# Second expert layer of two token pairs as seven block products, with rounded weight parts read back from DRAM

**Trace summary.** How to read it: one execution, slowest core, us unless ns; L and a number is a source line. 1 busy time by engine, 2 the same in 40 slices (tenths; PEclk the granted TensorE clock), 3 DMA queues, 4 the chain that set the end, 5 groups by cost and what they waited for, 6 DMA issues and landing times.

```text
span 1822.2 us, 27341 instructions
## 1 busy us (share of the span) xinstructions
PE 1811.9 (99%) x10158; PEld 1587.9 (87%) x10158; DVE 1040.0 (57%) x1752; ACT 817.8 (45%) x1400; POOL 1033.2 (57%) x731
## 2 busy tenths in 40 slices
PE   8999999999999999999999999999999999999999
PEld 4688788888999999999999999999999999999998
DVE  9877778577555355556545554555455545554553
ACT  9777788434343333343334433333333333333331
POOL 0233236867666566657675666666666666656661
PEclk9999999999999999999999999999999999999999
DMA  7676662121122122222111111111122111112110
GB/s 250 196 196 163 157 167 64 64 76 50 67 70 70 70 70 69 70 70 104 70 70 70 70 66 60 63 67 70 70 104 70 70 70 70 70 70 70 70 47 35
DMA packets 51043, 157.78 MB, mean 87 GB/s; under 512 B 14320, under 2 KB 22896, under 8 KB 36592
## 3 DMA queue, kind: packets, MB, share of 16 engines
q1 hardware_dynamic: 50784, 156.14, 26.7%
q10 hardware_dynamic: 144, 0.09, 0.0%
HBM read 140.88 MB, written 15.34 MB: 86 GB/s over the span
## 4 chain that ended last, share of the span: by engine, by line
PE 96%; POOL 0%; ACT 0%; DVE 0%; issue 0%; POOLq 0%
PE banks L771 14%; PE banks L772 14%; PE banks L770 14%; PE banks L736 13%; PE banks L740 13%; PE banks L738 13%; PE banks L654 5%; PE banks L620 4%; PE banks L599 2%; PE banks L600 2%; PE banks L569 0%; PE banks L669 0%; PE banks L625 0%; PE banks L612 0%; PE banks L570 0%; PE banks L788 0%
## 5 line engine op out<-in xcount | busy, mean ns | idle before, releaser
L1470 POOL TENSOR_TENSOR w_lo<-stage,w_hi 128x1024 fp32r<-128x1024 f32 (+1 forms) x288 | 648.4, 2267 | 510.0 <-ACT w_hi L976 509.3
L772 PE MATMUL banks<-w_hi,h_lo 128*128 128x512 f32 x1152 | 450.1, 391 | 0.0
L771 PE MATMUL banks<-w_lo,h_hi 128*128 128x512 f32 x1152 | 449.9, 391 | 0.0
L770 PE MATMUL banks<-w_hi,h_hi 128*128 128x512 f32 x1152 | 449.0, 390 | 0.0
L1345 DVE SCALAR_TENSOR_TENSOR h_lo<-corner,h_hi 128x384 fp32r<-128x384 f32 x384 | 409.2, 1093 | 0.0
L1241 DVE TENSOR_TENSOR u<-p_copy,banks 128x384 f32<-128x384 f32 x96 | 53.2, 554 | 490.2 <-PE banks L740 490.2
L1028 ACT ACTIVATE h_hi<-corner 128x384 fp32r<-128x384 f32 x384 | 196.4, 526 | 271.9 <-DVE corner L1339 268.9
L736 PE MATMUL banks<-x_hi,w_hi 128*128 128x384 f32 x896 | 300.9, 336 | 0.0
L740 PE MATMUL banks<-x_hi,w_lo 128*128 128x384 f32 x896 | 300.2, 335 | 0.0
L976 ACT ACTIVATE w_hi<-stage 128x1024 fp32r<-128x1024 f32 (+1 forms) x288 | 271.5, 973 | 8.7 <-POOL stage L1464 8.7
L1002 ACT ACTIVATE p_copy<-banks 128x384 f32<-128x384 f32 x96 | 47.4, 493 | 490.7 <-PE banks L740 490.7
(11 more groups left out here) (153 smaller groups left out, 2485.5 us busy)
## 6 DMA issues: line engine op xcount, KB each, us to landing
stage<-in_expert_w SPq DMA_DIRECT2D x96, 1024.0 KB, 4.8
raw<-in_qk SPq DMA_DIRECT2D x32, 576.0 KB, 6.8
bias_scratch<-bias_out SPq DMA_DIRECT2D x36, 288.0 KB, 2.9
bias<-bias_scratch SPq DMA_DIRECT2D x16, 288.0 KB, 3.6
bias<-bias_scratch SPq DMA_DIRECT2D x16, 256.0 KB, 5.0
v_main<-in_v SPq DMA_DIRECT2D x16, 256.0 KB, 2.8
bias<-in_last SPq DMA_DIRECT2D x16, 256.0 KB, 2.8
out<-total SPq DMA_DIRECT2D x4, 768.0 KB, 4.0
```

Source lines behind the costliest of these rows:

```text
L770: pe.matmul(dst, h_hi[:, g % 2, f, tokens], hi[:, f], start=fp == 0 and f == 0, stop=False)
L771: pe.matmul(dst, h_hi[:, g % 2, f, tokens], lo[:, f], start=False, stop=False)
L772: mm = pe.matmul(dst, h_lo[:, g % 2, f, tokens], hi[:, f], start=False, stop=fp == FPAIRS - 1 and f == 1)
L1470: pool.tensor_tensor(lo, of, hi.bitcast(F32), ALU.subtract).then_inc(w_split, 1)
```

**Timings so far.**

| | us |
|---|---|
| median of 3 runs (lowest to highest) | 1824.04 (1824.02 to 1824.42) |
| span of the profiled execution | 1822.2 |
| TensorE matmul busy | 1811.9 (99%) |
| VectorE busy | 1040.0 (57%) |
| GpSimd busy | 1033.2 (57%) |
| ScalarE busy | 817.8 (45%) |
| bytes moved by DMA | 157.78 MB, mean 87 GB/s |

**Task.**

```python
for e in range(E):                      # E = 8, F = 1024, D = 512, N = 2304
    h = np.maximum(x @ w1[e], 0.0)      # [N, D] @ [D, F]
    ye = h @ w2[e]                      # [N, F] @ [F, D]
    out += P[:, e:e + 1] * ye           # P: a weight of each token for each expert
```

**Modification.** The first token pair keeps the old scheme. During it, the high and low parts of all first-layer weights and of seven block combinations of the second-layer weights are stored in DRAM; VectorE forms the four sums of second-layer blocks and ScalarE and VectorE split them. The token weights are turned and stored as well. For the other two token pairs (16 slots of one expert and one pair, 28 beats each) all parts are loaded from DRAM, 256 KB for each first-layer product and 1 MB for each second-layer product. The second layer takes 7 block products instead of 8, each of 24 matmuls of 384 columns: the weights are stationary and the hidden layer streams, so the output is transposed, and is turned on the host. Since the sum over experts now runs over the products before they are combined, the token's weight is multiplied into the hidden layer. A beat on TensorE is one first-layer product and 6 matmuls of the second layer of the slot before. GpSimd has no weights to prepare in these two pairs.

```diff
-ALL = TILE_PAIRS * PERIODS
+LATE_PAIRS = TILE_PAIRS - 1
+SLOTS = LATE_PAIRS * E
+LATE = SLOTS * FPAIRS
 PRODUCTS = ((0, 0, True), (4, 1, True), (1, 0, False), (5, 1, False), (3, 0, True), (2, 1, True), (6, 0, False))
 NP = len(PRODUCTS)
-IN_ADVANCE = {1: {11: 0, 13: 1}, 2: {9: 0, 10: 1, 11: 2, 13: 3, 14: 4, 15: 5}}
...
+P1, P5, P2, P6, P3, P7, P4 = range(NP)
+WEIGHT_OF = (0, 3, 1, 4, 6, 5, 2)
+BEATS = NP * FPAIRS
+LAG = 2
+FACTORS = ("b11", "t1", "t3", "b22", "t2", "b21", "t4")
+TOTAL_OF = (P1, P5, P7, P3, P6, P2, P4)
+SECOND_OF = (0, 3, 5, 6, 4, 1, 2)
+RING = 3
...
+        w1_dram = nc.dram_tensor("w1_parts", [PERIODS, NP, P, 2 * BLOCK], F32, kind="Internal").ap()
+        w2_dram = nc.dram_tensor("w2_parts", [E, NP, P, FPAIRS, 2 * BLOCK], F32, kind="Internal").ap()
+        weight_dram = nc.dram_tensor("token_weights", [E * TOK, P], F32, kind="Internal").ap()
...
+            def store_first(g):
+
+                sp.dma_start(w1_dram[g].rearrange("k p d -> p k d"),
+                             w1[g % 2][:].rearrange("p k h f -> p k (h f)").bitcast(F32)).then_inc(w1_stored[g % 2], 16)
+
+            def store_second(g):
+
+                for w, (f, half) in enumerate(((0, 0), (1, 0), (1, 1))):
+                    sp.dma_start(w2_dram[g // FPAIRS, w, :, g % FPAIRS, :].rearrange("p (h d) -> p h d", h=2),
+                                 w2[g % 3][:, f, :, BLOCK * half:BLOCK * half + BLOCK].bitcast(F32)).then_inc(w2_stored[g % 3], 16)
+
+            def store_sums(g):
+
+                sp.wait_ge(s_split, g)
+                g = g % PERIODS
+                for half, part in enumerate((w2_sums_hi, w2_sums_lo)):
+                    sp.dma_start(w2_dram[g // FPAIRS, 3:NP, :, g % FPAIRS, BLOCK * half:BLOCK * half + BLOCK].rearrange(
+                        "s p d -> p s d"), part[:].bitcast(F32)).then_inc(s_stored, 16)
...
+            def load_late_first(period, c):
+
+                w = WEIGHT_OF[c]
+                if period < 2:
+                    sp.wait_ge(product_done, NP * (PERIODS - 2 + period) + [k[0] for k in PRODUCTS].index(w) + 1)
+                    sp.wait_ge(w1_stored[period], 16 * (PERIODS // 2))
+                else:
+                    sp.wait_ge(done[c], period - 1)
+                sp.dma_start(w1[period % 2][:, w].rearrange("p h f -> p (h f)").bitcast(F32),
+                             w1_dram[period % PERIODS, w]).then_inc(late_w1_in[period % 2][c], 16)
+
+            def load_late_second(q):
+
+                if q < RING:
+                    sp.wait_ge(y_done, TJ * E)
+                    if q == 0:
+                        for i in range(3):
+                            sp.wait_ge(w2_stored[i], 48 * len(range(i, PERIODS, 3)))
+                        sp.wait_ge(s_stored, 32 * PERIODS)
+                else:
+                    sp.wait_ge(l2_done, q - RING + 1)
+                sp.dma_start(ring_slot(q).rearrange("p f h d -> p (f h d)").bitcast(F32),
+                             w2_dram[q // NP % E, SECOND_OF[q % NP]].rearrange("p f d -> p (f d)")
+                             ).then_inc(late_w2_in[q % RING], 16)
...
+            for g in range(PERIODS):
+                if g + 2 <= PERIODS:
+                    sp.wait_ge(w_split, NW * (g + 1))
+                    if g > 0:
+                        sp.wait_ge(s_summed, SUMS * g)
+                    if g + 2 < PERIODS:
+                        load_weights(g + 2)
+                    else:
+                        sp.dma_start(stage[:, 0, 4 * BLOCK:RAW], expert_w[0, :, 4 * BLOCK:RAW]).then_inc(w_in[0], 16)
+                sp.wait_ge(w_split, NW * (g + 1))
+                if g == 0:
+                    store_first(0)
+                store_second(g)
+                if g + 1 < PERIODS:
+                    sp.wait_ge(w_split, NW * (g + 1) + 2)
+                    store_first(g + 1)
+                if g > 0:
+                    store_sums(g)
...
+            def second_product(n, j):
+
+                m, fp = divmod(j, FPAIRS)
+                q = NP * n + m
+                if fp == 0:
+                    pe.wait_ge(late_w2_in[q % RING], 16 * (q // RING + 1))
+                    if q < 2:
+                        pe.wait_ge(y_added, TJ * E)
+                    else:
+                        pe.wait_ge(m_kept, q - 1)
+                if fp % 2 == 0:
+                    pe.wait_ge(low_made, 2 * q + fp // 2 + 1)
+                w = ring_slot(q)
+                high, low = high_ring[q % 2][:, fp, :], second_factor(n, m, rounded=True)[:, fp, :]
+                for c in range(2):
+                    dst = banks[:, LATE_M + 2 * (q % 2) + c, 0:T]
+                    hi, lo = (w[:, fp, half, P * c:P * c + P] for half in range(2))
+                    pe.matmul(dst, hi, high, start=fp == 0, stop=False)
+                    pe.matmul(dst, hi, low, start=False, stop=False)
+                    mm = pe.matmul(dst, lo, high, start=False, stop=fp == FPAIRS - 1)
+                if fp == FPAIRS - 1:
+                    mm.then_inc(l2_done, 1)
+
+            def late_beat(n, b):
+                period, k = late_period(n, b), b % NP
+                if k in (0, 1) and period < LATE:
+                    late_product(period, (P1, P5)[k])
+                elif k == 2 and 0 < period <= LATE:
+                    late_product(period - 1, P4)
+                elif k > 2 and period < LATE:
+                    late_product(period, (P2, P6, P3, P7)[k - 3])
+                if (n, b) == (0, 1):
+                    for j in range(TJ):
+                        second_layer(PERIODS - 1, j)
+                if b < LAG and n > 1:
+                    second_product(n - 2, BEATS - LAG + b)
+                elif b >= LAG and n > 0:
+                    second_product(n - 1, b - LAG)
...
+            def start_u2(period):
+                act.wait_ge(done[P1], period + 1)
+                if period < 2:
+                    act.wait_ge(y_added, TJ * (E - 1) + period + 1)
+                else:
+                    act.wait_ge(c21_kept, period - 1)
+                act.activation(u2_bank(period), banks[:, 0, 0:T], ACT.Copy).then_inc(u2_started, 1)
+
+            def keep_p5(period):
+                act.wait_ge(done[P5], period + 1)
+                if period == 0:
+                    act.wait_ge(combined, 5 * PERIODS)
+                else:
+                    act.wait_ge(c22_summed, period)
+                act.activation(p1_copy[:], banks[:, LATE_C, 0:T], ACT.Copy).then_inc(p5_kept, 1)
...
+            def high_second(n, m, half):
+
+                q, name = NP * n + m, FACTORS[m]
+                if name[0] == "t":
+                    act.wait_ge(t_made[name], 2 * n + half + 1)
+                else:
+                    act.wait_ge({"b11": c11_kept, "b21": c21_kept, "b22": c22_kept}[name], FPAIRS * n + 2 * half + 2)
+                if q == 0:
+                    act.wait_ge(h_split, 4 * PERIODS)
+                elif q == 1:
+                    act.wait_ge(s_stored, 32 * PERIODS)
+                else:
+                    act.wait_ge(l2_done, q - 1)
+                act.activation(half_of(high_ring[q % 2], half), half_of(second_factor(n, m), half),
+                               ACT.Copy).then_inc(high_made, 1)
...
+            def sum_second(g):
+
+                if g > 1:
+                    dve.wait_ge(s_stored, 32 * (g - 1))
+                dve.wait_ge(w_in[g % 2], 16 * (g // 2 + 1))
+                a11, a21, a12, a22 = (w2_block(g, f, half) for f in range(2) for half in range(2))
+                s1, s2, s3, s4 = (w2_sums[:, i, :] for i in range(SUMS))
+                dve.tensor_tensor(s1, a21, a22, ALU.add).then_inc(s_summed, 1)
+                dve.tensor_tensor(s3, a11, a21, ALU.subtract).then_inc(s_summed, 1)
+                dve.wait_ge(s_summed, SUMS * (g - 1) + 1)
+                dve.tensor_tensor(s2, s1, a11, ALU.subtract).then_inc(s_summed, 1)
+                dve.wait_ge(s_summed, SUMS * (g - 1) + 3)
+                dve.tensor_tensor(s4, a12, s2, ALU.subtract).then_inc(s_summed, 1)
+
+            def split_second(g):
+
+                dve.wait_ge(s_rounded, g)
+                dve.tensor_tensor(w2_sums_lo[:], w2_sums[:], w2_sums_hi[:].bitcast(F32),
+                                  ALU.subtract).then_inc(s_split, 1)
...
+            def finish_c12(period):
+
+                n, fp = divmod(period, FPAIRS)
+                block = hidden_block(n, "b12")[:, fp, :]
+                rows_free(n, period, 2)
+                dve.wait_ge(done[P3], period + 1)
+                dve.wait_ge(u2_kept, period + 1)
+                dve.tensor_tensor(block, u2[:], banks[:, LATE_C, 0:T], ALU.add).then_inc(c12_summed, 1)
+                dve.wait_ge(c12_summed, period + 1)
+                dve.scalar_tensor_tensor(block, block, 0.0, token_weight(n, 1), ALU.max, ALU.mult).then_inc(c12_kept, 1)
...
+            def low_second(n, m, half):
+
+                q = NP * n + m
+                dve.wait_ge(high_made, 2 * q + half + 1)
```

(147 more changed lines are left out.)

506 lines of the change are left out of this document (380 added, 126 removed).

**Estimate beforehand.** TensorE was taken as the bound: 1824 us before, less 57 us of matmul time, plus 14 us (8 us for the first pair, 6 us for scheme change and ends), gave 1781 us, range 1764 to 1822 us.

**Outcome.** The kernel now needs 8.6% more time.

The kernel after the change takes 1981.38 us (median of 4 runs, 1980.82 to 1983.96), beside 1824.23 us for the kernel before on the same chip: a ratio of 1.0861 with a 95% interval of 1.0846 to 1.0876. It is 157 us slower. The profiled execution has a span of 1979.0 us at a mean granted TensorE clock of 0.964.

The account below looks back on a forecast made before the run.

Parts of the forecast that it names:

- TensorE bounds the kernel: Second token pair before the change: TensorE busy all of a 200 us window, so matmul time taken out is time gained.
- 57 us gained in the late pairs: Second layer, 64 of 96 periods: 42 matmuls of 384 columns take 7.30 us instead of 8.20 us, 57 us less.
- 6 us for the change of scheme, the first and last late slots and the tail: Allowance of 6 us added for the change of scheme, the first and last late slots and the longer tail.
- VectorE busy for 35 to 45 us a late slot: Late slots of about 58 us: VectorE's passes and sums were estimated at 35 to 45 us, so they fit.
- Late loads at 250 GB/s and a DMA share of about 0.7: Late slots: loads of 14.7 MB a slot, 250 GB/s, at a DMA share of about 0.7.
- The rival named as strongest: First pair: stores reach only 250 GB/s, periods take 18.9 us, 109 us more, about 1876 us; chance of slower 0.11.
- "I allow 8 us" for the first pair: First pair: 8 us added for loads and stores at 305 GB/s and five more VectorE passes beside a busy GpSimd.
- The sign: Whole kernel: forecast faster, 1781 us against 1824 us; chances faster 0.87, within 0.2% 0.02, slower 0.11.

**Why the prediction was wrong.**

The main cause of the measured outcome, 1981.4 us where 1781 us were forecast, is new work in VectorE's program in the first token pair. The change gives VectorE the four second-layer weight sums of each period, in a single buffer. Their forming stands between the end of one period and the next period's first combine, VectorE's addition of the first two products, which TensorE's fourth product waits for. The first pair grew by 170 us, from 504 us. With the sums' store and the wait for its landing left out, 98 us of that came back (the kernel took 1875.9 us). With the sums' passes, their rounding and the reload's wait on them left out too, so did the other 72 us (1806.0 us), and the first pair took 504 us again. Both kernels load as many bytes in the late pairs as the kernel after, but compute with other weights. The shares hold for this order of leaving out: with everything kept and only the low part of the sums taken earlier in the period, the kernel took 1893.3 us, 88 us less. Part of each share is the clock: TensorE's mean granted clock in the first pair was 0.91 in the kernel after, 0.96 without the store and 1.00 without the sums.

Point by point:

- TensorE bounds the kernel, and matmul time taken out is time gained. Right as to the matmuls: where nothing stopped TensorE in the late pairs (the kernel with one sum moved, below), 4849 of 384 columns took 840.00 us, 0.173 us each, and 0.174 us was forecast. It holds only while nothing else stops TensorE, and in the first pair something did.
- 57 us gained in the late pairs (64 x 0.90 is 57.6), less 6 us for the change of scheme, the first and last late slots and the tail. The size was wrong: the late part went from 1004 to 990 us, a gain of 14 us. About 25 us of the shortfall are 15 stops of TensorE at slot boundaries: VectorE waited for an unfinished second-layer product before it could form one sum (t1), and the short addition that TensorE's next first-layer product needs stood behind it. With that one sum moved two beats later the late part took 958 us and the kernel 1954.6 us. Another 9 us are one wait of TensorE for the weights at the change of scheme.
- VectorE busy for 35 to 45 us a late slot: right. It was busy for 555 us of 840 us; slot boundaries there lie 60.1 us apart, which makes 39.7 us a slot. The busy share says nothing of the stops, though: VectorE was busy for 0.66 of the time and still stopped TensorE.
- Late loads at 250 GB/s and a DMA share of about 0.7: near, 252 GB/s at a share of 0.76.
- The rival named as strongest, stores that don't fit the DMA engines: it fell. With 2.6 of the 3.7 MB of stores a period left out the kernel took 2003.1 us in one run, not less; and with those 2.6 MB alone kept, the first pair took 504 us at a DMA share of 0.70.
- "I allow 8 us" for the first pair. This is the step that failed: 170 us were measured. The prediction counted five passes beside GpSimd and the bytes of the stores, as busy time and as bandwidth, and had no term for the loop through them: low part, store, landing, next sums, combine. That loop could be read in the kernel: VectorE waits for the landing of its own sums (`s_stored`) before it forms the next, at the end of its period, and the combine comes right behind them. In the trace of the kernel after, 2.3 us for the low part in the mean, 5.0 us of waiting until the store has landed (154.3 us in 31 times) and 1.5 us for the sums stand one behind the other, 8.8 us in all. In the kernel before, VectorE had been idle for 4.7 us a period ahead of that combine (line of the view of groups, its window 341 to 818 us; count, busy us and mean ns, idle us before):

```profile
L1241 DVE TENSOR_TENSOR u<-p_copy,banks 128x384 f32<-128x384 f32 x30 | 16.6, 554 | 140.0 <-PE banks L740 140.0
```

  The difference, 4.1 us in 31 periods, gives 127 us. That is an estimate: it leaves out the small slack between the combine and TensorE's fourth product, and that VectorE's low parts of the hidden layer were shorter than before (855 ns in the mean, not 1126 ns). Measured were 121 us of idle time of TensorE. The lowered clock added the rest: the same matmuls were busy for 552 us in place of 504 us, and so it came to 170 us.

The sign came out wrong because that term is three times the whole gain forecast. The kernel without the sums' work, which leaves out four of the seven second-layer combinations and so computes something else, was faster than the kernel before by 18 us (ratio 0.99); its late pairs took 986 us. With the 27 us of the moved sum taken off as well that would be about 1779 us, close to the forecast. This is an estimate from two runs; no run had both.

The Trainium skill says in Perfetto Trace Analysis (Tensor Engine Instruction) that VectorE, ScalarE and GpSimd work through their instructions strictly in order. This case's trace agrees: the combine of 0.55 us stood behind the 4.8 us for which the sums ahead of it waited.

**What to carry to other kernels.**

When work is put on an engine that isn't the bottleneck, list what each new instruction waits for and which old instruction stands behind it in that engine's program; a busy share of 0.6 says nothing of it. A buffer that is computed, stored and overwritten in place makes a loop through the store's landing, so it calls for a second buffer (not tried here) or for a gap in the schedule as long as pass, landing and next pass together. And when a wait is moved out of the way, look for what else its late instruction releases. Here, with the sums formed behind the last combine of a period, the wait on the store fell from 154 to 7 us, but the weight buffer was reloaded later, ScalarE waited for it ahead of a copy that the combine needs, and the kernel still took 1948.3 us, only 33 us less.

**What the runs showed of the hardware.**

Passes of VectorE with both inputs in SBUF were stretched by GpSimd's work here, and those with one input in a PSUM bank were not. In the kernel after, a weight sum of 128 x 256 took 0.42 us while GpSimd stood waiting for weights. In the kernel without the sums' store, where the two engines' work met, two of them took 1.95 and 2.62 us (start us, us, instruction):

```profile
584.32 1.95 DVE L1776 TENSOR_TENSOR w_sums<-stage 128x256 f32<-128x256 f32 x1
586.19 2.62 DVE L1777 TENSOR_TENSOR w_sums<-stage 128x256 f32<-128x256 f32 x1
588.74 0.41 DVE L1779 TENSOR_TENSOR w_sums<-w_sums,stage 128x256 f32<-128x256 f32 x1
```

GpSimd in that stretch, three passes in 7.9 us, to 588.5 us:

```profile
580.60 7.93 POOL L2079 TENSOR_TENSOR w<-stage,w 128x1024 fp32r<-128x1024 f32 x3
```

A combine of two first-layer products into the hidden layer (`corner`), which reads a bank, took 554 ns in the mean in both kernels. So a wait taken away can return as longer passes: the passes on the sums cost 202 us of busy time once nothing held them apart from GpSimd, and 128 us in the kernel after. The Trainium skill says in SBUF — State Buffer (Who interferes with whom) that a VectorE instruction with two SBUF inputs and a GpSimd instruction that reads SBUF exclude each other through a shared port. These rows agree with it.

The granted clock fell behind long gaps of TensorE. In the first pair it was 0.52 in the 4 us behind a gap of 6.9 us. At the change of scheme in the kernel after (windows of 4 us; busy us and instructions of each engine, granted clock, DMA share, GB/s):

```profile
core 0: us, PE busy (x) PEld busy (x) DVE busy (x) ACT busy (x) POOL busy (x), PEclk, DMA share, GB/s
1012.00:1016.00 4.00, 0.00 (x0) 0.00 (x0) 0.14 (x1) 0.00 (x0) 0.00 (x0) 0.97 1.01 422
1016.00:1020.00 4.00, 0.03 (x1) 0.03 (x1) 0.00 (x0) 0.00 (x0) 0.00 (x0) 0.50 1.00 406
1020.00:1024.00 4.00, 4.00 (x13) 4.00 (x14) 0.00 (x0) 0.47 (x1) 0.00 (x0) 0.50 1.00 284
1024.00:1028.00 4.00, 4.00 (x19) 4.00 (x18) 1.26 (x3) 0.49 (x1) 0.00 (x0) 0.75 1.04 391
```

TensorE had stood still for 9 us; the clock went to 0.50, the 1.2 GHz level, and in the first full window after the gap it started 13 matmuls, where 4 us at 0.173 us each have 23. In the same way the 121 us of idle time in the first pair became 170 us of loss.
